# The half-needed eighth pass of a three-pass product, run as two 64-row passes of two groups

## The chip, the cores and the metric

The kernel runs on one core of one Trainium2 chip. The metric is the device time of one execution in microseconds (us).

## What is computed

The reference has three parts in a row. The first is a recurrent scan over 768 steps for 4 x 8 heads of 40 numbers. Its output, seen as 3072 rows of 320 numbers, goes through two dense parts:

```
x   = scan(r, k, v, w, a, b)                       # 3072 x 320
x2  = ((x @ w_a) * (x @ w_b)) @ w_out              # w_a, w_b 320 x 1536; w_out 1536 x 320
p   = probs / (sum(probs) + 1e-9)                  # 3072 x 4
out = sum over e of p[:, e] * (relu(x2 @ w1[e]) @ w2[e])   # 4 experts, w1 320 x 1024, w2 1024 x 320
```

Everything is float32. In the kernel the dense products take each operand as a high part (rounded to the narrower float type that the tensor engine multiplies fast) and a low part (what the rounding left), and add high x high, low x high and high x low.

## The kernel before, in words

**The scan** fills the first half of the time. Its matmuls (lines 214 to 375) come in several shapes: whole 128 x 128 weights, and in the inversion of triangular matrices also 32 x 32 and 64 x 64 blocks (lines 281, 292, 295, 303, 311), with whole ones between them. The change does not touch it.

**The dense parts** follow. A tile is 512 rows of x; there are 6 (NT). In the first part each tile runs 12 column groups of 128 columns (G1), and each group has two first products, with `wA` and with `wB`, whose results are multiplied. In the second part each of the 4 experts runs 6 tiles of 8 groups (G2), each group with one first product, whose result goes through relu. A first product (`first_product`, the matmul at line 847) writes 128 x 512 sums into one of four PSUM banks of `hps`. A second product (`second_product`, lines 855 to 857) turns a group's hidden values into 4 x 3 matmuls of 320 columns each, accumulated in `ops` over all groups of the tile.

**The eight passes.** The contraction has 320 rows: two blocks of 128 and a last one of 64. The host lays the last 64 rows of the weights into the third block twice, in partitions 0 to 63 and again in 64 to 127, and x likewise. Pass 2 multiplies this third block of the weights by the high part of x. In partitions 64 to 127 GpSimd has replaced the weights by their low part (lines 834 to 836), so this single pass carries high x high in the one half of the rows and low x high in the other. The other passes are two high x high, two low x high and two high x low. The eighth pass, (2, 1, 2) in `PASSES`, is high x low for the last 64 rows. It streams all 128 partitions, of which only those with the high part of the weights are needed.

**Order on the tensor engine.** It is written out by hand. In the first part a group's turn is: first product of `wA`, first product of `wB`, and then the second product of two groups earlier (LAG = 2). In the second part it is one first product and then the second product of two groups earlier; group 2 has no second product behind it, and group 3 has those of groups 0 and 1.

**Who waits for whom.** The last pass of a group raises `hf` (hidden full). In the second part ScalarE waits for it and writes the relu of the bank to `hh` (line 1026), VectorE then writes the low part to `hl` (line 1145), and the second product of this group waits for both. A first product waits until the group that used its bank four groups earlier has its `hh` and `hl`. In the first part ScalarE copies the `wA` bank (line 1008), VectorE multiplies it by the `wB` bank (line 1122), ScalarE rounds (line 1012), GpSimd writes the low part (line 1223). The weights are loaded by DMA, rounded by ScalarE (line 820) and split by GpSimd (`pool_job`), ahead of use. `wlo` tells that a group's weights are ready.

Of the kernel before, what the change touches and what calls it, by code (L numbers as in the profile page):

```python
# [5 lines left out]
F32 = mybir.dt.float32  # L6
F32R = mybir.dt.float32r
ALU = mybir.AluOpType
# [3 lines left out]
P = 128  # L12
# [8 lines left out]
HB = 64  # L21
# [25 lines left out]
NT = N // TT  # L47
# [4 lines left out]
G1 = F1 // P  # L52
G2 = F2 // P
# [5 lines left out]
def build(nc, wflat, w2, a2, kb2, rT, vT, vtok, wa, wb, wo, w1, w2e, dp, out):  # L59
# [4 lines left out]
    with top:  # L64
# [3 lines left out]
        def pair_of(name):  # L68
# [10 lines left out]
            hf=pair_of("half_full"), he=pair_of("half_free"),  # L79
# [24 lines left out]
        def both(name, shape):  # L104
# [40 lines left out]
        xh = [sb(dense, f"xh{i}", [P, KT, TT], F32R) for i in range(2)]  # L145
        xl = [sb(dense, f"xl{i}", [P, KT, TT], F32R) for i in range(2)]
        hh = sb(dense, "hh", [P, 4, TT], F32R)
        hl = sb(dense, "hl", [P, 4, TT], F32R)
        wA = sb(dense, "wA", [P, G1, 5, P], F32R)
        wB = sb(dense, "wB", [P, G1, 5, P], F32R)  # L150
# [18 lines left out]
        hps = top.enter_context(nc.psum_tensor("hps", [P, 4, TT], F32))  # L169
        ops = top.enter_context(nc.psum_tensor("ops", [P, QT, 512], F32))  # L170

        d = dict(
            raw=[sem(f"weights_loaded{i}") for i in range(RAWS)], whi=sem("weights_hi"), wlo=sem("weights_lo"),
            wmid=sem("weights_lo_but_last_rows"),
            xr=sem("x_tile_loaded"), xh=sem("x_hi"), xl=sem("x_lo"), dp=sem("probs_loaded"), pr=sem("probs_ready"),
            hf=sem("hidden_full"), acp=sem("a_copied"), abm=sem("ab_ready"), hh=sem("hidden_hi"), hl=sem("hidden_lo"),
            ou=sem("second_done"), xs=sem("x2_rows_ready"), xsd=sem("x2_dup_ready"), tf=sem("x2_turned"),
            x2=sem("x2_ready"), zero=sem("acc_zeroed"), acc=sem("acc_ready"), st=sem("out_stored"),
        )
# [602 lines left out]
        pos2 = {job: i for i, job in enumerate(jobs2)}  # L782
        TAIL = NJ2 - 2

        def w_slot(kind, f):
            if kind in "a1":
                return wA[:, f]
            if kind == "b":
                return wB[:, f]
            if kind == "o":  # L790
                return wO[:, f]
            return w2_of(f)
# [29 lines left out]
        def pool_job(pool, i, e):  # L822
            kind, f = (jobs1 if e is None else jobs2)[i]
            slot = i % RAWS
            pool.wait_ge(d["whi"], (i if e is None else NJ1 + NJ2 * e + i) + 1)
            w = w_slot(kind, f)
            sub = nc.gpsimd.tensor_tensor
            if kind in "ab1":
                r3 = raw[:, slot, :].rearrange("p (k c) -> p k c", k=3)
                sub(w[:, 3:5, :], r3[:, 0:2, :], w[:, 0:2, :].bitcast(F32), ALU.subtract).then_inc(d["wmid"], 1)  # L830

                ab_before = 2 * f + "ab".index(kind) if e is None else 2 * G1 + G2 * e + f
                pool.wait_ge(d["wmid"], ab_before + 1)
                sub(w[HB:P, 2, :], r3[HB:P, 2, :], w[HB:P, 2, :].bitcast(F32), ALU.subtract).then_inc(d["wlo"], 1)
                pool.wait_ge(d["wlo"], (i if e is None else NJ1 + NJ2 * e + i) + 1)
            else:
                sub(w[:, 1, :], raw[:, slot, 0:DM], w[:, 0, :].bitcast(F32), ALU.subtract).then_inc(d["wlo"], 1)

        PASSES = ((0, 0, 0), (1, 0, 1), (2, 0, 2), (3, 0, 0), (4, 0, 1), (0, 1, 0), (1, 1, 1), (2, 1, 2))

        def first_product(bank, w, par, some=range(8)):
            for q, (k, low, x) in enumerate(PASSES):
                if q not in some:
                    continue
                i = nc.tensor.matmul(hps[:, bank, :], w[:, k, :], (xl if low else xh)[par][:, x, :],  # L847
                                     start=(q == 0), stop=(q == len(PASSES) - 1))
            return i

        def second_product(f, groups, w):
            for q in range(QT):
# [31 lines left out]
        def pe_tile1(pe, t, par, fresh):  # L884

            pe.wait_ge(d["xh"], t + 1)
            if not fresh:
                pe.wait_ge(d["xl"], t + 1)
            for f in range(G1):
                g = G1 * t + f  # L890
                if fresh:
                    pe.wait_ge(d["wlo"], 3 * f + 2)
                if not (fresh and f < 2):
                    pe.wait_ge(d["acp"], g - 1)
                    pe.wait_ge(d["abm"], g - 1)
                if fresh and f == 0:

                    first_product(0, wA[:, f], par, range(5))
                    first_product(1, wB[:, f], par, range(5))
                    pe.wait_ge(d["xl"], 1)  # L900
                    first_product(0, wA[:, f], par, range(5, 8))
                    first_product(1, wB[:, f], par, range(5, 8)).then_inc(d["hf"], 1)
                else:
                    first_product((2 * f) % 4, wA[:, f], par)
                    first_product((2 * f + 1) % 4, wB[:, f], par).then_inc(d["hf"], 1)
                if not fresh and f < LAG:
                    pe_second1(pe, t - 1, G1 - LAG + f, False)
                if not fresh and f == LAG:
                    pe_turn(pe, t - 1)
                for k in second_at(f):  # L910
                    pe_second1(pe, t, k, fresh)
# [12 lines left out]
        def pe_tile2(pe, t, e, par, before):  # L924

            pe.wait_ge(d["xh"], NT + t + 1)
            if before is not None:
                pe.wait_ge(d["xl"], NT + t + 1)
            for f in range(G2):
                g = G1 * NT + G2 * t + f  # L930
                pe.wait_ge(d["wlo"], NJ1 + NJ2 * e + pos2[("1", f)] + 1)
                if before is None and f < 4:
                    pe.wait_ge(d["abm"], G1 * NT)
                else:
                    pe.wait_ge(d["hh"], g - 3)
                    pe.wait_ge(d["hl"], g - 3)
                if before is None and f == 0:
                    first_product(0, wA[:, f], par, range(5))
                    pe.wait_ge(d["xl"], NT + 1)
                    first_product(0, wA[:, f], par, range(5, 8)).then_inc(d["hf"], 1)  # L940
                else:
                    first_product(f % 4, wA[:, f], par).then_inc(d["hf"], 1)
                if before is not None and f < LAG:
                    pe_second2(pe, t - 1, before, G2 - LAG + f)
                for k in second_at(f):
                    pe_second2(pe, t, e, k)
# [31 lines left out]
        def act_split1(act, t, par, early):  # L978

            act.wait_ge(d["xr"], XDMAS * 16 * (t + 1))  # L980
            if not early:
                act.wait_ge(d["hf"], G1 * (t - 1))
            nc.scalar.activation(xh[par][:, :, :], xr[:, :, :], ACT.Copy).then_inc(d["xh"], 1)  # L983

        def act_split2(act, t, n, par):

            act.wait_ge(d["hf"], G1 * NT + G2 * (t - 1) if not (isinstance(t, int) and t == 0) else G1 * (NT - 1))
            nc.scalar.activation(xh[par][:, :, :], x2[:, :, bass.ds(n * TT, TT)], ACT.Copy).then_inc(d["xh"], 1)  # L988

        def act_rows(act, t):  # L990
# [11 lines left out]
        def act_tile1(act, t, par, early, split, jobs):  # L1002
            for f in range(G1):
                g = G1 * t + f
                act.wait_ge(d["hf"], g + 1)
                if not (early and f < 2):
                    act.wait_ge(d["abm"], g - 1)
                nc.scalar.activation(asb[:, f % 2, :], hps[:, (2 * f) % 4, :], ACT.Copy).then_inc(d["acp"], 1)  # L1008
                act.wait_ge(d["abm"], g + 1)
                if not (early and f < 4):  # L1010
                    act.wait_ge(d["ou"], g - 3)
                nc.scalar.activation(hh[:, f % 4, :], ab[:, f % 2, :], ACT.Copy).then_inc(d["hh"], 1)  # L1012
                jobs(f)
                if not early and f == 1:
                    act_rows(act, t - 1)
                if not early and f == 2:
                    act_x2(act, t - 1)
                if f == 4 and split:
                    act_split1(act, t + 1, 1 - par, early)

        def act_tile2(act, t, split, jobs):
            for f in range(G2):
                g = G1 * NT + G2 * t + f
                act.wait_ge(d["hf"], g + 1)
                act.wait_ge(d["ou"], g - 3)
                nc.scalar.activation(hh[:, f % 4, :], hps[:, f % 4, :], ACT.Relu).then_inc(d["hh"], 1)  # L1026
                jobs(f)
                if f == 3:
                    split()
# [200 lines left out]
        def _(pool):  # L1230
# [42 lines left out]
            def job(i, e):  # L1273
                pool_job(pool, i, e)
# [115 lines left out]
```

## Time and profile before

| what | value |
|---|---|
| median of 3 runs | 2185.33 us (2184.42 to 2185.36) |
| span of the profiled execution, first to last instruction | 2182.7 us |
| median of the runs less that span | 2.6 us |
| mean granted TensorE clock over the span | 0.980 |
| TensorE matmul busy (PE) | 2094.6 us, 96% of the span, 16840 matmuls |
| weight loads busy (PEld) | 1936.5 us, 89% |
| VectorE, ScalarE, GpSimd busy | 978.4, 643.1, 666.3 us |

PE is the tensor engine multiplying, PEld the same engine loading weights, which can run under a matmul. A matmul's time in the profile runs from its start to the end of its pipeline, so neighbouring matmuls overlap in the record: the distance between starts is the pace, not the duration. DVE is VectorE, ACT ScalarE, POOL GpSimd. Of the profiled execution the profile gives the span alone; the runs' times hold some microseconds around it.

### The profile page before, as it was taken

Reading aid. Unit: us, or ns where it says so; the run is one execution under the profiler, and the core shown is the slowest. Engines: PE = TensorE matmul, PEld = TensorE weight load, DVE = VectorE, ACT = ScalarE, POOL = GpSimd, SP = SyncE. Lnnn points to the kernel's source line nnn. Section 1 sums busy time; section 2 is a strip of 40 time slices with the busy share of each in tenths; the row PEclk is TensorE's granted clock in tenths of the full one; section 3 lists DMA queues with packets and bytes.
Section 4 is the critical chain, followed back from the end, with each engine's and each line's share of the span. In section 5 each row is a group of like instructions: output and inputs, shape, how many; then the busy total and the mean of one; then the engine's idle time right before and its main releaser. Section 6 shows DMA issues by size and latency. Waiting matters only on the chain.

```text
span 2182.7 us, 43033 instructions
## 1 busy us (share of the span) xinstructions
PE 2094.6 (96%) x16840; PEld 1936.5 (89%) x16840; DVE 978.4 (45%) x1618; ACT 643.1 (29%) x1479; POOL 666.3 (31%) x489
## 2 busy tenths in 40 slices
PE   2899999999999999999799999999999999999998
PEld 2899999999999999999688888888999999999998
DVE  6777776666777766676111111112222222222222
ACT  1233323333333323333342222232223223223221
POOL 5333223333332333332383322342013114114100
PEclk9699999999999999999799999999999999999999
DMA  3101222221012222210230000010001001001000
GB/s 84 50 23 40 57 60 59 60 59 55 20 47 57 59 59 59 60 51 23 78 96 15 15 1 29 0 47 7 1 5 49 1 0 53 0 0 39 24 22 26
DMA packets 46829, 81.35 MB, mean 37 GB/s; under 512 B 5615, under 2 KB 32240, under 8 KB 46688
## 3 DMA queue, kind: packets, MB, share of 16 engines
q1 hardware_dynamic: 46688, 79.19, 12.9%
q8 instruction: 122, 2.00, 0.4%
q14 instruction: 19, 0.16, 0.0%
HBM read 71.30 MB, written 7.87 MB: 36 GB/s over the span
## 4 chain that ended last, share of the span: by engine, by line
PE 88%; DVE 6%; issue 3%; POOL 1%; ACT 1%; DMA 1%; SPq 0%; DVEq 0%; ACTq 0%; POOLq 0%
PE hps L847 27%; PE ops L857 7%; PE ops L856 7%; PE ops L855 7%; PE half L272 6%; PE half L264 6%; PE wide L331 2%; PE wide L363 2%; PE wide L372 2%; PE small L219 2%; PE wide L329 2%; PE wide L375 2%; PE wide L248 2%; PE small L214 2%; PE small L215 2%
## 5 line engine op out<-in xcount | busy, mean ns | idle before, releaser
L847 PE MATMUL hps<-xh,wA 128*128 128x512 f32 x1320 | 349.5, 395 | 17.1 <-ACT xh L983 11.4
L1145 DVE SCALAR_TENSOR_TENSOR hl<-hps,hh 128x512 fp32r<-128x512 f32 x192 | 132.8, 692 | 494.7 <-ACT hh L1026 494.7
L847 PEld LDWEIGHTS hps<-xh,wA 128*128 128x128 f32 x1320 | 239.2, 189 | 54.7 <-issue 11.7
L1026 ACT ACTIVATE hh<-hps 128x512 fp32r<-128x512 f32 x192 | 115.0, 599 | 501.6 <-PE hps L847 501.6
L857 PE MATMUL ops<-wB,hl 128*128 128x320 f32 x768 | 237.3, 309 | 0.0
L856 PE MATMUL ops<-wB,hh 128*128 128x320 f32 x768 | 237.1, 309 | 0.0
L855 PE MATMUL ops<-wB,hh 128*128 128x320 f32 x768 | 236.5, 308 | 0.0
L847 PE MATMUL hps<-xl,wA 128*128 128x512 f32 x792 | 223.5, 391 | 0.0
L1216 POOL TENSOR_TENSOR xl<-x,xh 128x1536 fp32r<-128x1536 f32 x23 | 80.8, 3513 | 411.7 <-ACT xh L988 411.7
L272 PE MATMUL half<-zs,ttc 128*128 128x64 f32 x1536 | 198.2, 280 | 5.1 <-DVE zs L558 5.1
L1122 DVE TENSOR_TENSOR ab<-asb,hps 128x512 f32<-128x512 f32 x72 | 49.5, 688 | 327.8 <-ACT asb L1008 327.8
L272 PEld LDWEIGHTS half<-zs,ttc 128*128 128x128 f32 x1536 | 185.0, 195 | 8.1 <-DVE zs L558 5.6
L264 PE MATMUL half<-tf,nt 128*128 128x64 f32 x1536 | 187.2, 277 | 0.2 <-DVE tf L564 0.2
L264 PEld LDWEIGHTS half<-tf,nt 128*128 128x128 f32 x1536 | 180.4, 194 | 1.1 <-DVE tf L564 0.3
L847 PEld LDWEIGHTS hps<-xl,wA 128*128 128x128 f32 x792 | 149.5, 189 | 33.1 <-DVE xl L1195 0.3
L643 POOL TENSOR_TENSOR rvm<-rvm,masku 128x768 f32<-128x768 f32 x32 | 60.5, 1892 | 379.7 <-ACT rvm L445 379.7
L1223 POOL TENSOR_TENSOR hl<-ab,hh 128x512 fp32r<-128x512 f32 x72 | 93.2, 1295 | 232.9 <-ACT hh L1012 232.5
L855 PEld LDWEIGHTS ops<-wB,hh 128*128 128x128 f32 x768 | 144.2, 188 | 6.5
L856 PEld LDWEIGHTS ops<-wB,hh 128*128 128x128 f32 x768 | 144.2, 188 | 6.5
L857 PEld LDWEIGHTS ops<-wB,hl 128*128 128x128 f32 x768 | 144.2, 188 | 0.0
L643 POOL TENSOR_TENSOR ka<-ka,masku 128x768 f32<-128x768 f32 x32 | 58.1, 1816 | 239.4 <-ACT ka L445 239.4
L567 DVE STREAM_TRANSPOSE ttc<-tf 128x768 f32<-128x768 f32 x128 | 125.2, 978 | 4.4
(149 smaller groups left out, 3969.2 us busy)
## 6 DMA issues: line engine op xcount, KB each, us to landing
rw<-in_w SPq DMA_DIRECT2D x34, 312.0 KB
ra<-in_a SPq DMA_DIRECT2D x34, 312.0 KB
rkb<-in_kb SPq DMA_DIRECT2D x34, 312.0 KB
raw<-in_w SPq DMA_DIRECT2D x32, 192.0 KB, 2.3
raw<-in_w2e SPq DMA_DIRECT2D x32, 160.0 KB, 2.3
vk<-in_vtok SPq DMA_DIRECT2D x32, 120.0 KB, 3.0
wn<-in_wflat SPq DMA_DIRECT2D x16, 240.0 KB, 9.4
rt<-in_rT SPq DMA_DIRECT2D x32, 120.0 KB
```

The costliest lines, as they stand in the source:

```text
L264: i = mm(half[p][:, c * 64:c * 64 + 64], nt[p][:, c, :], upper(tf[u][p][:, c, :], v), start=True, stop=True)
L272: i = mm(half[p][:, c * 64:c * 64 + 64], ttc[p][:, c, :], zs[p][:, c, :], start=True, stop=True)
L567: nc.vector.transpose(flat(ttc[p][:, :, :]), flat(tf[u][p][:, :, :])).then_inc(s["tt"][p], 1)
L643: return nc.gpsimd.tensor_tensor(dst.rearrange("p (a c) t -> p a (c t)", a=2), dst.rearrange("p (a c) t -> p a (c t)", a=2), masku[:, :].u ...
L847: i = nc.tensor.matmul(hps[:, bank, :], w[:, k, :], (xl if low else xh)[par][:, x, :], start=(q == 0), stop=(q == len(PASSES) - 1))
L855: nc.tensor.matmul(o, hh[:, f % 4, cols], w[:, 0, :], start=(f == 0), stop=False)
L856: nc.tensor.matmul(o, hh[:, f % 4, cols], w[:, 1, :], start=False, stop=False)
L857: i = nc.tensor.matmul(o, hl[:, f % 4, cols], w[:, 0, :], start=False, stop=(f == groups - 1))
L1026: nc.scalar.activation(hh[:, f % 4, :], hps[:, f % 4, :], ACT.Relu).then_inc(d["hh"], 1)
L1145: nc.vector.scalar_tensor_tensor(out=hl[:, f % 4, :], in0=hps[:, f % 4, :], scalar=0.0, in1=hh[:, f % 4, :].bitcast(F32), op0=ALU.max, op1 ...
L1216: nc.gpsimd.tensor_tensor(xl[par][:, :, :], x2[:, :, bass.ds(n * TT, TT)], xh[par][:, :, :].bitcast(F32), ALU.subtract).then_inc(d["xl"], 1)
L1223: nc.gpsimd.tensor_tensor(hl[:, f % 4, :], ab[:, f % 2, :], hh[:, f % 4, :].bitcast(F32), ALU.subtract).then_inc(d["hl"], 1)
```

## The change

The eighth pass of each first product becomes a pass over 64 partitions only, and the eighth passes of two groups run one right after the other, one on partitions 0 to 63, the other on 64 to 127. In the first part the two are the `wA` and `wB` products of one group; in the second part they are those of an even group and the odd group after it, so that the even group's last pass is moved behind the seven passes of the odd one, and behind the second product in between. For this the operand of the second of the pair has its high and low halves exchanged: GpSimd writes the low part into the half that the side does not use. Every first product now raises `hf` itself, and the counts waited for change with that.

```diff
+        def side(kind, f):
+            return dict(a=0, b=1).get(kind, f % 2)
+
+        def half_of(i):
+            return slice(HB * i, HB * i + HB)
...
-                sub(w[HB:P, 2, :], r3[HB:P, 2, :], w[HB:P, 2, :].bitcast(F32), ALU.subtract).then_inc(d["wlo"], 1)
+                lo = half_of(1 - side(kind, f))
+                sub(w[lo, 2, :], r3[lo, 2, :], w[lo, 2, :].bitcast(F32), ALU.subtract).then_inc(d["wlo"], 1)
...
-        PASSES = ((0, 0, 0), (1, 0, 1), (2, 0, 2), (3, 0, 0), (4, 0, 1), (0, 1, 0), (1, 1, 1), (2, 1, 2))
-
-        def first_product(bank, w, par, some=range(8)):
+        PASSES = ((0, 0, 0), (1, 0, 1), (2, 0, 2), (3, 0, 0), (4, 0, 1), (0, 1, 0), (1, 1, 1))
+
+        def first_product(bank, w, par, some=range(len(PASSES))):
             for q, (k, low, x) in enumerate(PASSES):
                 if q not in some:
                     continue
-                i = nc.tensor.matmul(hps[:, bank, :], w[:, k, :], (xl if low else xh)[par][:, x, :],
-                                     start=(q == 0), stop=(q == len(PASSES) - 1))
-            return i
+                nc.tensor.matmul(hps[:, bank, :], w[:, k, :], (xl if low else xh)[par][:, x, :],
+                                 start=(q == 0), stop=False)
+
+        def last_rows(banks, ws, par):
+            for i, (bank, w) in enumerate(zip(banks, ws)):
+                nc.tensor.matmul(hps[:, bank, :], w[half_of(i), 2, :], xl[par][half_of(i), 2, :],
+                                 start=False, stop=True).then_inc(d["hf"], 1)
...
                 else:
                     first_product((2 * f) % 4, wA[:, f], par)
-                    first_product((2 * f + 1) % 4, wB[:, f], par).then_inc(d["hf"], 1)
+                    first_product((2 * f + 1) % 4, wB[:, f], par)
+                last_rows(((2 * f) % 4, (2 * f + 1) % 4), (wA[:, f], wB[:, f]), par)
...
                 else:
-                    first_product(f % 4, wA[:, f], par).then_inc(d["hf"], 1)
+                    first_product(f % 4, wA[:, f], par)
+                if f % 2:
+                    last_rows(((f - 1) % 4, f % 4), (wA[:, f - 1], wA[:, f]), par)
...
-                act.wait_ge(d["hf"], g + 1)
+                act.wait_ge(d["hf"], 2 * g + 2)
...
-                act.wait_ge(d["hf"], g + 1)
+                act.wait_ge(d["hf"], G1 * NT + g + 1)
```

## Rows read from the trace of the kernel before

**Rows 1.** Busy time by stretch, dense parts; last three columns clock, DMA share, GB/s

```profile
core 0: us, PE busy (x) PEld busy (x) DVE busy (x) ACT busy (x) POOL busy (x), PEclk, DMA share, GB/s
1145.00:1480.00 335.00, 334.72 (x1769) 296.33 (x1767) 49.72 (x80) 95.22 (x155) 107.57 (x87) 1.00 0.06 17
...
1500.00:2182.00 682.00, 676.90 (x3777) 614.35 (x3775) 176.30 (x284) 163.04 (x258) 127.29 (x95) 1.00 0.06 18
```

**Rows 2.** PE's waits in the dense parts: us in total, times, longest

```profile
PE hps L847 <- POOL wB L834: 3.1, 3, 1.5
PE hps L847 <- ACT xh L988: 2.6, 1, 2.6
PE ops L881 <- DVE xs L1108: 1.7, 1, 1.7
```

**Rows 3.** Timeline, PE, first dense tile: start us, us, what, idle before

```profile
1118.44 1.42 PE L847 MATMUL hps<-xh,wA 128*128 128x512 f32 x5 [0.44 <-POOL wB L834]
```

**Rows 4.** Groups by line, PE, high-part passes of the first products: busy us, mean ns

```profile
L847 PE MATMUL hps<-xh,wA 128*128 128x512 f32 x1320 | 349.5, 395 | 17.1 <-ACT xh L983 11.4 <-POOL wB L834 3.1 <-ACT xh L988 2.6
...
L847 PE MATMUL hps<-xh,wB 128*128 128x512 f32 x360 | 94.3, 392 | 0.0
```

**Rows 5.** Timeline, one group of the second part, all engines

```profile
1607.71 1.30 PE L847 MATMUL hps<-xh,wA 128*128 128x512 f32 x5
1607.99 0.60 ACT L1026 ACTIVATE hh<-hps 128x512 fp32r<-128x512 f32 x1 [3.00 <-PE hps L847]
...
1608.72 0.69 DVE L1145 SCALAR_TENSOR_TENSOR hl<-hps,hh 128x512 fp32r<-128x512 f32 x1 [0.41 <-ACT hh L1026]
1608.85 0.84 PE L847 MATMUL hps<-xl,wA 128*128 128x512 f32 x3
1609.30 0.19 PEld L855 LDWEIGHTS ops<-wB,hh 128*128 128x128 f32 x1
1609.53 0.30 PE L855 MATMUL ops<-wB,hh 128*128 128x320 f32 x1
...
1609.67 0.31 PE L856 MATMUL ops<-wB,hh 128*128 128x320 f32 x1
```

**Rows 6.** Timeline, scan, from whole passes to 64-row passes

```profile
452.57 0.28 PE L331 MATMUL wide<-rt,vt 128*128 128x128 f32 x1
452.78 0.13 PEld L303 LDWEIGHTS half<-tf,nt 64*64 64x64 f32 x1
452.78 0.27 PE L303 MATMUL half<-tf,nt 64*64 64x64 f32 x1
```

**Rows 7.** Timeline, scan, from 64-row passes back to whole ones

```profile
454.17 0.22 PE L303 MATMUL half<-tf,nt 64*64 64x64 f32 x1
454.32 0.19 PEld L219 LDWEIGHTS small<-rhs,tf 128*128 128x128 f32 x1
```

**Rows 8.** Timeline, scan, a switch where only the rows change

```profile
457.00 0.27 PE L354 MATMUL wide<-ident,ut 128*40 128x128 f32 x1
457.20 0.10 PEld L357 LDWEIGHTS small<-ident,st 40*40 40x40 f32 x1 [0.21 <-issue]
```

**Rows 9.** Timeline, scan, first whole pass behind a switch

```profile
411.94 0.19 PEld L248 LDWEIGHTS wide<-kb,aab 128*128 128x128 f32 x1
411.94 0.38 PE L248 MATMUL wide<-kb,aab 128*128 128x128 f32 x1
```

**Rows 10.** Line L248, all its matmuls: ns min/median/max, first and last start

```profile
L248 PE MATMUL wide<-kb,aab x384: 274/275/579, 40.8 to 975.2; 128*128 128x128 f32 x192
```

**Rows 11.** Timeline, scan, 32-row passes on separate blocks

```profile
448.57 0.11 PEld L292 LDWEIGHTS half<-z,ttc 32*32 32x32 f32 x2
448.57 0.22 PE L292 MATMUL half<-z,ttc 32*32 32x32 f32 x2
448.58 0.10 PEld L295 LDWEIGHTS half<-ttc,z 32*32 32x32 f32 x1
448.58 0.21 PE L295 MATMUL half<-ttc,z 32*32 32x32 f32 x1
...
448.62 0.20 PE L292 MATMUL half<-z,ttc 32*32 32x32 f32 x2
```

More of the change, by code:

```diff
@@ L900, in pe_tile1 @@
                     pe.wait_ge(d["xl"], 1)
-                    first_product(0, wA[:, f], par, range(5, 8))
-                    first_product(1, wB[:, f], par, range(5, 8)).then_inc(d["hf"], 1)
+                    first_product(0, wA[:, f], par, range(5, 7))
+                    first_product(1, wB[:, f], par, range(5, 7))
                 else:
                     first_product((2 * f) % 4, wA[:, f], par)
-                    first_product((2 * f + 1) % 4, wB[:, f], par).then_inc(d["hf"], 1)
+                    first_product((2 * f + 1) % 4, wB[:, f], par)
+                last_rows(((2 * f) % 4, (2 * f + 1) % 4), (wA[:, f], wB[:, f]), par)
                 if not fresh and f < LAG:
@@ L939, in pe_tile2 @@
                     pe.wait_ge(d["xl"], NT + 1)
-                    first_product(0, wA[:, f], par, range(5, 8)).then_inc(d["hf"], 1)
+                    first_product(0, wA[:, f], par, range(5, 7))
                 else:
-                    first_product(f % 4, wA[:, f], par).then_inc(d["hf"], 1)
+                    first_product(f % 4, wA[:, f], par)
+                if f % 2:
+                    last_rows(((f - 1) % 4, f % 4), (wA[:, f - 1], wA[:, f]), par)
                 if before is not None and f < LAG:
@@ L981, in act_split1 @@
             if not early:
-                act.wait_ge(d["hf"], G1 * (t - 1))
+                act.wait_ge(d["hf"], 2 * G1 * (t - 1))
             nc.scalar.activation(xh[par][:, :, :], xr[:, :, :], ACT.Copy).then_inc(d["xh"], 1)
         def act_split2(act, t, n, par):
-            act.wait_ge(d["hf"], G1 * NT + G2 * (t - 1) if not (isinstance(t, int) and t == 0) else G1 * (NT - 1))
+            act.wait_ge(d["hf"], 2 * G1 * NT + G2 * (t - 1) if not (isinstance(t, int) and t == 0) else 2 * G1 * (NT - 1))
             nc.scalar.activation(xh[par][:, :, :], x2[:, :, bass.ds(n * TT, TT)], ACT.Copy).then_inc(d["xh"], 1)
```

## The prediction

> **What bounds the kernel now.** I read the busy time by stretch first. In the dense parts, which alone change, the tensor engine is busy for 334.72 of 335 us in a stretch of the first part and for 676.90 of 682 in the second, at full granted clock, while VectorE, ScalarE and GpSimd are busy for at most a third [rows 1]. Then the waits of the tensor engine: behind the start there are five in 1100 us, three for weights split by GpSimd (3.1 us) and one each at the change from the first to the second part, for VectorE's rows and for ScalarE's rounded tile [rows 2]. So nothing else sets the end here: what the change takes out of or puts into the tensor engine's stream goes into the time one for one. The timeline of one group gives the prices in that stream [rows 5]. Eight passes take from 1607.71 to 1609.53, 0.2275 us each from start to start, and a pass of a second product 0.14 to 0.15. The weights of a pass cost nothing of their own: those of line 855 begin at 1609.30, while the eighth pass still streams. Last I looked in the scan, where whole passes and passes over 64 or 32 rows follow each other, for what a change between the two costs.
>
> **How often.** The high-part passes are 1320 + 360 = 1680 [rows 4], five to a group, so there are 336 first products and 168 pairs: 72 in the first part, 96 in the second.
>
> **What is removed.** Per pair two whole passes, 2 x 0.2275 = 0.455 us. If two 64-row passes could be slipped in like any other pass and ran at the same time, the pair would take the place of one whole pass: a gain of 0.22 us per pair.
>
> **What is added: two changes of the array's shape per pair.** In front of the pair the array goes from 128 rows to 64, behind it back to 128. The scan shows what happens there. The last whole pass of line 331 starts at 452.57 and lasts 0.28, to 452.85, and the weights of the first 64-row pass begin at 452.78 [rows 6]: not under the running pass, as in the dense parts, but 0.07 before its recorded end. On the way back the last 64-row pass ends at 454.17 + 0.22 = 454.39 and the whole weights begin at 454.32, again 0.07 before [rows 7]. Where only the rows change (128 to 40, with 40 columns before and after) it is 457.27 against 457.20, the same 0.07 [rows 8]. So what counts is the change of rows by itself, in either direction, whatever the width. The Trainium skill, TensorEngine Tiling (Array Packing), Tiling Modes, Key Properties, has this as a rule: a change of tiling mode drains the engine, a change of tile within a mode does not; the trace agrees, with 0.07 us in each of the three pairs of rows, and by the rule alone the sum would have the same sign.
>
> The second half of the price is that the weights are now loaded with nothing over them. The first whole pass behind such a switch takes 0.38 us [rows 9] where the line's median is 0.275 [rows 10]: 0.10 more, with 128 columns of weights as here.
>
> **Do the two 64-row passes run together?** The 32-row passes of lines 292 and 295 do. Two weight loads fit into 0.11 us where one takes 0.10, two passes into 0.22 where one takes 0.21, and the next round of three begins 0.05 after the first [rows 11]; each starts some 0.01 behind the other. But there each of them writes other PSUM partitions, and here both write all 128, in two banks. The bounds are 0.01 us from one start to the next, as in those rows, and 0.2275, as for two whole passes. I take 0.01, because rows 11 are the only ones with separate row blocks. The skill's page TensorE: Matmul & The Clock Gate, Part 3 (The mechanism), says that passes on separate row groups start about 4 ns apart, and gives a speed-up of 3.07 for four of them with 512 columns; no run here shows that for full width, and by it the sum stays as it is below, against the larger one of the third rival.
>
> **The sum for one pair**, from the start of the last whole pass (0):
>
> - Before: the two eighth passes start at 0.23 and 0.455, the second product at 0.68, and its first pass ends at 0.68 + 0.30 = 0.98 [rows 5].
> - After: the whole pass ends at 0.39 [rows 4]; the first half weights begin 0.07 before, at 0.32; that pass ends at 0.32 + 0.10 + 0.39 = 0.81, the other at 0.82; the weights of the second product begin at 0.75, and its first pass ends at 0.75 + 0.10 + 0.31 = 1.16.
>
> The difference is 0.18 us lost per pair: two switches at 0.20 each, less 0.22 gained. Over 168 pairs that is 30.2 us. Some of it is hidden in the first tile, where the tensor engine waits three times for weights; the last of these waits is in front of the eighth group (1118.44, 0.44 us) [rows 2, 3]. The seven pairs ahead of it cost 7 x 0.18 = 1.3, of which I count 1.0 as hidden (bounds 0 and 1.3). The rest is 29.2 us.
>
> **Edits that I cost at nothing.** GpSimd's low part of 64 rows goes to the other half: the same size, and it is ahead of use apart from those three waits. The second signal of a pair changes counts only; ScalarE waits for the pair in the first part as it did for the group. In the second part the even group's last pass moves behind a second product and seven passes. Its results are due later: after the pair, the tensor engine runs twelve passes of a second product (12 x 0.145 = 1.74) and seven of a first (1.59), 3.3 us, before it wants `hl` of the even group. ScalarE began 0.12 us behind the end of the last pass, took 0.60, and VectorE 0.69 some 0.13 later [rows 5]: 1.55 us. The cover is 1.8 us; without it each of the 96 pairs would pay what is missing. The odd group comes 0.60 to 0.69 us later and is wanted another 3.3 us later. Behind ScalarE's `hf` wait stand the rounding of the next tile (after group 3) and weight jobs, which are due a tile later; VectorE's sum of the last tile stands behind `hl` of group 1, and group 0's second product, which waits for it, comes only after groups 2 and 3. No DMA moves.
>
> The sum stands against the profiled span: 2182.7 + 29.2 = 2211.9. The runs' median is 2.6 above the span, so 2214.5.
>
> **The rivals.**
>
> - *The switch does not drain here, and the passes run together.* The pair then takes the place of one pass: 0.215 us gained x 168 = 36 us, 2149. For it speaks that loads of the dense parts do begin under a running pass [rows 5]; against it, rows 6 to 8. It decides where a switch costs less than 0.11 us in place of 0.20. This is the rival on the other side: 8 in 100.
> - *A 64-row pass of these operands runs as a whole pass*, with empty rows and no switch: two passes as before, 2185. The rows with switches are of the scan's full float type, the dense operands of the other. With it goes the case that only one of the two switches drains (0.20 - 0.22, about 3 us gained). Together 11 in 100.
> - *The passes drain and run one after the other.* The second ends 0.22 later: 0.40 x 168 less 1 = 66 us, 2251.5. For it: both write all PSUM partitions. 10 in 100.
> - *They run together, but the two loads follow one another*, 0.10 later: 0.28 x 168 less 1 = 46 us, 2231. Rows 11 speak against it, but for 32 columns. 9 in 100.
>
> **How the numbers follow.** The sum as worked out has 62 in 100. A rounding of 0.01 in each of its four steps is 0.03 to 0.04 per pair, some 6 us, so by itself it lies between 2207 and 2222. The last two rivals are slower as well: 81 in 100 for slower. About 0.2% (4.4 us) is what a measurement here can tell from no change; 11 in 100 lie within, 8 are faster. The range takes in the sum and the two slower rivals, from 2200 to 2253, and leaves out the rest.
>
> **What the profile after would show.** At each pair, the weights of the first 64-row pass begin some 0.07 us before the recorded end of the whole pass in front, not 0.2 us earlier; the second pass starts about 0.01 behind the first; the weights of the second product begin 0.07 before the end of the pair. Two groups of the second part take 16 x 0.2275 + 24 x 0.145 = 7.1 us before and 0.18 more after; no new wait for `hh` or `hl` appears. I am wrong if the half weights load under the whole pass (faster), if the second pass starts some 0.23 behind the first (slower still), or if the tensor engine waits for ScalarE or VectorE in the second part.

## The result, and the profile after

| | us | to before |
|---|---|---|
| before, median of 4 runs | 2184.88 (2184.28 to 2185.36) | |
| after, median of 4 runs | 2212.77 (2211.59 to 2213.48) | 1.0133, 95% interval 1.0121 to 1.0145 |
| predicted | 2214.5 (2200 to 2253) | |

The kernel became 27.9 us slower, 1.3%. The span went from 2182.7 to 2211.2 us, 28.5 more.

Busy time by stretch of the kernel after, dense parts, with the columns of [rows 1]:

```profile
core 0: us, PE busy (x) PEld busy (x) DVE busy (x) ACT busy (x) POOL busy (x), PEclk, DMA share, GB/s
1150.00:1490.00 340.00, 340.00 (x1746) 276.01 (x1745) 48.47 (x75) 94.35 (x153) 106.03 (x86) 1.00 0.06 17
1510.00:2210.00 700.00, 695.37 (x3788) 591.00 (x3786) 168.37 (x284) 151.54 (x258) 129.82 (x95) 1.00 0.06 17
```

The tensor engine is as full as before, at the same clock. But its weight loads are now busy for 276 of 340 us where it was 296 of 335: there are gaps in the loading that a full PE column does not show, since a pass counts as busy until its pipeline is empty. The waits of the tensor engine in the dense parts:

```profile
PE hps L854 <- ACT xh L997: 11.3, 1, 11.3
PE hps L854 <- POOL wB L841: 3.1, 2, 2.2
PE hps L854 <- ACT xh L1002: 2.6, 1, 2.6
PE ops L892 <- DVE xs L1122: 1.7, 1, 1.7
```

The first is the start of the dense parts; the others answer to [rows 2]. There is no new wait for `hh` or `hl`. So the time went into the stream itself. Timeline of one pair in the second part (all engines; x2 are two instructions merged):

```profile
1623.40 0.61 PE L854 MATMUL hps<-xl,wA 128*128 128x512 f32 x2
1623.94 0.19 PEld L859 LDWEIGHTS hps<-xl,wA 64*128 64x128 f32 x2 [0.35 <-issue]
1623.94 0.50 PE L859 MATMUL hps<-xl,wA 64*128 64x512 f32 x2
1624.37 0.19 PEld L866 LDWEIGHTS ops<-wB,hh 128*128 128x128 f32 x1 [0.24 <-issue]
1624.37 0.42 PE L866 MATMUL ops<-wB,hh 128*128 128x320 f32 x1
...
1624.62 0.31 PE L867 MATMUL ops<-wB,hh 128*128 128x320 f32 x1
```

The last whole pass ends at 1623.40 + 0.61 = 1624.01, and the weights of the 64-row passes begin at 1623.94: 0.07 before its end, as in [rows 6]. Both loads together take 0.19 and both passes 0.50, the time of one each: they do run together. A pass of 512 columns usually takes 0.39, so 0.11 of the 0.50 is its own weight load with nothing over it. The pair ends at 1624.44, the next weights begin 0.07 before that, and the first pass behind takes 0.42 in place of 0.31. Both switches are there at the predicted price. Line 859 in full (ns min/median/max, first and last start; then what the engine was idle for before it, in us and times):

```profile
L859 PE MATMUL hps<-xl,wA x264: 492/498/502, 1082.4 to 2199.4; 64*128 64x512 f32 x132
...
  issue: 59.2, 168
```

The weight loader stood idle 168 times in front of a pair, 59.2 us in all, 0.35 each, and never for another engine. The spread of these passes, 492 to 502 ns, shows that no pair escapes; the 72 on `wB`, in the same view, lie between 491 and 502.

### The profile page after: what moved, and what is told of

It is laid out like the page before. It is cut to its first block, busy times and chain, and to the rows that moved or that the text cites. A ratio compares the mean times of both kernels' runs of the same rounds, so it can differ in the third digit from the quotient of the medians.

```text
span 2211.2 us, 43117 instructions
## 1 busy us (share of the span) xinstructions
PE 2123.1 (96%) x16840; PEld 1890.9 (86%) x16840; DVE 970.5 (44%) x1618; ACT 631.1 (29%) x1479; POOL 665.6 (30%) x489
## 4 chain that ended last, share of the span: by engine, by line
PE 88%; DVE 6%; issue 3%; POOL 1%; ACT 1%; DMA 0%; SPq 0%; DVEq 0%; ACTq 0%; POOLq 0%
PE hps L854 24%; PE ops L866 8%; PE ops L868 7%; PE ops L867 7%; PE half L272 6%; PE half L264 6%; PE hps L859 3%; PE wide L331 2%; PE wide L363 2%; PE wide L372 2%; PE wide L329 2%; PE small L219 2%; PE wide L375 2%; PE small L214 2%; PE small L215 2%
## 5 line engine op out<-in xcount | busy, mean ns | idle before, releaser
L1159 DVE SCALAR_TENSOR_TENSOR hl<-hps,hh 128x512 fp32r<-128x512 f32 x192 | 125.2, 687 | 529.4 <-ACT hh L1040 523.1
L1040 ACT ACTIVATE hh<-hps 128x512 fp32r<-128x512 f32 x192 | 105.9, 595 | 544.0 <-PE hps L859 544.0
L866 PE MATMUL ops<-wB,hh 128*128 128x320 f32 x768 | 247.0, 322 | 0.0
L867 PE MATMUL ops<-wB,hh 128*128 128x320 f32 x768 | 236.6, 308 | 0.0
L854 PE MATMUL hps<-xl,wA 128*128 128x512 f32 x528 | 163.4, 391 | 0.0
L854 PEld LDWEIGHTS hps<-xl,wA 128*128 128x128 f32 x528 | 99.7, 189 | 22.6
```

What stands on the lines that cost most here:

```text
L866: nc.tensor.matmul(o, hh[:, f % 4, cols], w[:, 0, :], start=(f == 0), stop=False)
L867: nc.tensor.matmul(o, hh[:, f % 4, cols], w[:, 1, :], start=False, stop=False)
L1159: nc.vector.scalar_tensor_tensor(out=hl[:, f % 4, :], in0=hps[:, f % 4, :], scalar=0.0, in1=hh[:, f % 4, :].bitcast(F32), op0=ALU.max, op1 ...
```

## The experiments

Each ratio is against runs of the kernel before, made beside it on the same chip.

**The order alone.** The eighth passes in their new places, but whole.

```diff
-                nc.tensor.matmul(hps[:, bank, :], w[half_of(i), 2, :], xl[par][half_of(i), 2, :],
+                nc.tensor.matmul(hps[:, bank, :], w[:, 2, :], xl[par][:, 2, :],
```

> The eighth passes stay in the new order, two one behind the other, but stream all 128 rows. Theory (the two changes of the array's rows cost about 0.20 us each, the order nothing): as before the change, 2185 us, within 2. Rival (the later results of the even group, or the moved signals, cost the time): the 16 us of the second part stay, about 2201 or more.

Measured: 2183.76 us, ratio 0.9995 (0.9985 to 1.0004). Timeline of PE at the same place of a tile:

```profile
1622.00 0.61 PE L854 MATMUL hps<-xl,wA 128*128 128x512 f32 x2
1622.45 0.62 PE L859 MATMUL hps<-xl,wA 128*128 128x512 f32 x2
1622.90 0.30 PE L866 MATMUL ops<-wB,hh 128*128 128x320 f32 x1
```

The passes follow at 0.225 to 0.23 and the second product directly behind. Later results of the even group cost nothing that can be measured (the interval is 3 us down and 1 up); the loss belongs to the 64-row shape.

**Both on the same rows.** The halves are not exchanged, and both passes of a pair use partitions 0 to 63.

```diff
-            return dict(a=0, b=1).get(kind, f % 2)
+            return 0
...
-                nc.tensor.matmul(hps[:, bank, :], w[half_of(i), 2, :], xl[par][half_of(i), 2, :],
+                nc.tensor.matmul(hps[:, bank, :], w[half_of(0), 2, :], xl[par][half_of(0), 2, :],
```

> Both 64-row passes of a pair on partitions 0 to 63, the weights laid out for it. Theory (on separate halves the second pass costs almost nothing): it now starts a full pass, 0.22 to 0.23 us, behind the first, so 168 x 0.22 = 37 us more than the changed kernel, about 2250. Rival (the passes do not really run together, and what is lost in the change is the second pass): no difference, 2213.

Measured: 2250.55 us, ratio 1.0300 (1.0278 to 1.0322); against the 1.0133 of the change that is 0.0167 x 2184.9 = 36 us more, 37 were expected. Timeline:

```profile
1621.17 0.29 PEld L859 LDWEIGHTS hps<-xl,wA 64*128 64x128 f32 x2 [0.35 <-issue]
1621.17 0.73 PE L859 MATMUL hps<-xl,wA 64*128 64x512 f32 x2
...
1621.83 0.19 PEld L866 LDWEIGHTS ops<-wB,hh 128*128 128x128 f32 x1 [0.36 <-issue]
```

The two passes now take 0.73 in place of 0.50, and the next weights begin 0.66 after the first in place of 0.43: 0.23 x 168 = 39 us. The halves do what they are for. The switches stay: the idle in front of the loads is the same 0.35.

**One of the two.** The second 64-row pass is left out: one product of each pair lacks high x low of its last 64 rows. (Its seventh pass moves ahead of the remaining one, so that its sum can be closed.)

```diff
-            for i, (bank, w) in enumerate(zip(banks, ws)):
-                nc.tensor.matmul(hps[:, bank, :], w[half_of(i), 2, :], xl[par][half_of(i), 2, :],
-                                 start=False, stop=True).then_inc(d["hf"], 1)
+            nc.tensor.matmul(hps[:, banks[1], :], ws[1][:, 1, :], xl[par][:, 1, :], start=False, stop=True)
+            nc.tensor.matmul(hps[:, banks[0], :], ws[0][half_of(0), 2, :], xl[par][half_of(0), 2, :],
+                             start=False, stop=True).then_inc(d["hf"], 2)
```

> The second 64-row pass of each pair is left out, so one product of each pair lacks high x low of its last 64 rows; both signals are raised by the first. Theory: the second pass costs 0.003 us, so 0.5 us less than the changed kernel, about 2212. Rival (the second pass has a price of its own): up to 168 x 0.23 = 38 us less, 2175.

Measured: 2214.35 us, ratio 1.0137 (1.0119 to 1.0154). Taking out 168 passes of 512 columns saves nothing that can be measured, where the rival had 38 us and the interval is some 4 us to either side: the second of two passes on separate halves is free.

**No eighth pass.** Seven passes; high x low of the last 64 rows is missing everywhere.

```diff
-        PASSES = ((0, 0, 0), (1, 0, 1), (2, 0, 2), (3, 0, 0), (4, 0, 1), (0, 1, 0), (1, 1, 1))
+        PASSES = ((0, 0, 0), (1, 0, 1), (2, 0, 2), (3, 0, 0), (4, 0, 1), (0, 1, 0))
...
-            for i, (bank, w) in enumerate(zip(banks, ws)):
-                nc.tensor.matmul(hps[:, bank, :], w[half_of(i), 2, :], xl[par][half_of(i), 2, :],
+            for bank, w in zip(banks, ws):
+                nc.tensor.matmul(hps[:, bank, :], w[:, 1, :], xl[par][:, 1, :],
```

> All eighth passes are left out (high x low of the last 64 rows is missing in every first product); the seventh passes of a pair stand where the 64-row passes stood. Theory (the tensor engine alone sets the time): 2 x 0.2275 x 168 = 76 us less than before the change, 2108; the 64-row pair of the changed kernel then costs 104 us, 0.62 us each, of which 0.23 is the streaming and 0.40 the two switches. Rival (ScalarE or VectorE become the bound when the passes go): less is saved, above 2120.

Measured: 2108.94 us, ratio 0.9653 (0.9635 to 0.9672), 76.7 us less than the 2185.67 beside it. Nothing else becomes the bound, so the stream's prices can be read off: two whole passes cost 76.7 / 168 = 0.46 us, the 64-row pair (27.9 + 76.7) / 168 = 0.62, of which 0.23 streams. The two switches together cost 0.40.

**One part at a time.** The other part has whole passes in the new order.

```diff
+        def last_whole(banks, ws, par):
+            for bank, w in zip(banks, ws):
+                nc.tensor.matmul(hps[:, bank, :], w[:, 2, :], xl[par][:, 2, :],
+                                 start=False, stop=True).then_inc(d["hf"], 1)
...
-                    last_rows(((f - 1) % 4, f % 4), (wA[:, f - 1], wA[:, f]), par)
+                    last_whole(((f - 1) % 4, f % 4), (wA[:, f - 1], wA[:, f]), par)
```

That is the kernel with 64-row pairs in the first part alone; the other one exchanges the call in the first part.

> 64-row pairs in the first dense part alone (72 pairs); the second part has whole eighth passes in the new order. Theory (a fixed price per pair, 0.17 us by the changed kernel's trace): 72 x 0.17 = 12 us more than before the change, 2197. Rival (the loss comes with the moved order of the second part): about 2185 plus what the first tile's waits add, or 2201 and more.

> 64-row pairs in the second dense part alone (96 pairs); the first part has whole eighth passes. Theory: 96 x 0.17 = 16 us more than before the change, 2201; with the first part alone it adds up to the whole change. Rival (the loss sits in the first part and its first tile): about 2185.

Measured: 2194.12 us, ratio 1.0042 (1.0026 to 1.0058), for the first part, and 2202.55 us, ratio 1.0078 (1.0059 to 1.0096), for the second: about 9 and 17 us for 72 and 96 pairs, where 12 and 16 were expected; the first interval reaches from 6 to 13 us. Within the intervals the loss is spread as the pairs are, and 0.0042 + 0.0078 makes up the 0.0133 of the whole.

**Four to a switch.** If the price is per switch, more 64-row passes behind each should pay. In the first part four banks are filled in two groups; the four last passes then go on the halves 0, 1, 0, 1. The second part stays whole.

```diff
-                nc.tensor.matmul(hps[:, bank, :], w[half_of(i), 2, :], xl[par][half_of(i), 2, :],
+                nc.tensor.matmul(hps[:, bank, :], w[half_of(i % 2), 2, :], xl[par][half_of(i % 2), 2, :],
...
-                last_rows(((2 * f) % 4, (2 * f + 1) % 4), (wA[:, f], wB[:, f]), par)
+                if f % 2:
+                    last_rows(range(4), (wA[:, f - 1], wB[:, f - 1], wA[:, f], wB[:, f]), par)
```

> First part: the 64-row passes of four products (two groups) together, on the halves 0, 1, 0, 1, so half as many switches for the same 64-row passes; second part: whole passes. Theory (the price is per switch): 36 times 0.40 + 2 x 0.2275 in place of 4 x 0.2275, that is 36 x -0.055 = -2 us against before the change, 2183. Rival (the price is per 64-row pass): as with pairs, 2197. Between them, if the weights of the second round are not loaded under the first: 36 x 0.05 = 2 us more than before, 2187.

Measured: 2225.64 us, ratio 1.0193 (1.0179 to 1.0207): 42 us slower than before, worse than either expectation. The waits of PE in the first part (us, times, longest):

```profile
PE hps L854 <- POOL wB L841: 14.3, 6, 4.5
PE ops L871 <- ACT x L1020: 14.0, 5, 3.4
...
PE ops L897 <- DVE xs L1128: 5.1, 6, 1.7
```

Weights in the first tile are waited for 14.3 us in place of 3.1, and there is a new wait of some 3 us per tile for ScalarE's copy of the last tile's turned result. In ScalarE's order that copy stands behind its work on group 2, whose products now end together with those of group 3. With VectorE's rows (5.1 in place of 1.7) and one new wait of 1.4 us the new waits are 30 of the 42 us. The other 12 are in the stream itself. Busy time, clock and DMA of the first tile and of the five behind it (columns of [rows 1]), first in the kernel before, then in this one, and last the stretch behind one of the new waits:

```profile
1077.90:1145.50 67.60, 64.52 (x312) 55.33 (x313) 9.95 (x15) 29.90 (x59) 54.75 (x68) 0.96 0.37 108
1145.50:1485.60 340.10, 335.72 (x1778) 297.12 (x1776) 50.56 (x81) 98.41 (x158) 109.07 (x88) 1.00 0.06 17
```

```profile
1075.80:1159.20 83.40, 69.12 (x312) 55.01 (x313) 9.10 (x12) 28.61 (x58) 53.13 (x67) 0.92 0.30 88
1159.20:1526.00 366.80, 344.00 (x1778) 287.80 (x1776) 50.55 (x83) 95.40 (x160) 109.67 (x89) 0.98 0.06 16
...
1182.00:1185.50 3.50, 3.42 (x14) 3.46 (x15) 0.69 (x1) 1.05 (x2) 1.79 (x2) 0.57 0.02 5
```

The same 2090 matmuls keep PE busy for 12.9 us more, and the granted clock of both stretches is lower, 0.92 and 0.98 in place of 0.96 and 1.00. Behind the wait that ends at 1182.08 (2.7 us) it was 0.57, so for the most part at the lower level. Here a wait cost more than its length. Where nothing is waited for, the timeline of PE shows what a switch of four costs:

```profile
1156.71 0.49 PE L859 MATMUL hps<-xl,wA 64*128 64x512 f32 x1
1156.72 0.49 PE L859 MATMUL hps<-xl,wB 64*128 64x512 f32 x1
1157.05 0.39 PE L859 MATMUL hps<-xl,wA 64*128 64x512 f32 x1
1157.05 0.39 PE L859 MATMUL hps<-xl,wB 64*128 64x512 f32 x1
...
1159.24 1.32 PE L854 MATMUL hps<-xh,wA 128*128 128x512 f32 x5
...
1164.23 1.30 PE L854 MATMUL hps<-xh,wA 128*128 128x512 f32 x5
...
1167.49 0.49 PE L859 MATMUL hps<-xl,wA 64*128 64x512 f32 x1
```

The second round starts 0.34 behind the first (0.11 load and 0.23 streaming) and takes the plain 0.39: its weights load under the first. Two groups take 1167.49 - 1156.71 = 10.78 us. In the kernel before, two groups of the first part, without a wait in them, take the same 1179.22 - 1168.44 = 10.78:

```profile
1168.44 1.30 PE L847 MATMUL hps<-xh,wA 128*128 128x512 f32 x5
...
1179.22 1.30 PE L847 MATMUL hps<-xh,wA 128*128 128x512 f32 x5
```

So the switch pair is paid for, no more; 0.055 less was expected. In the group behind the four passes the high-part passes go slower: from start to start its two fives take 1.16 and 1.15 us (from 1159.24 and 1160.86) where those of before take 1.13 and 1.14 (from 1168.44 and 1170.25). That uses up what the switch saves; why stays open. The expected size was wrong for the whole kernel through waits that the new order made and the lower clock behind them, and by these 0.05 us for the switch.

The same in both parts, the second part with its second products four groups behind (in the tile loop the products of groups 0 to 3, their last passes, then the second products of the tile before, and so on; weight jobs and VectorE's sum follow that order):

```diff
-                if f % 2:
-                    last_rows(((f - 1) % 4, f % 4), (wA[:, f - 1], wA[:, f]), par)
-                if before is not None and f < LAG:
-                    pe_second2(pe, t - 1, before, G2 - LAG + f)
-                for k in second_at(f):
-                    pe_second2(pe, t, e, k)
+                if f % 4 == 3:
+                    last_rows(range(4), [wA[:, f - 3 + i] for i in range(4)], par)
+                if before is not None and f == 3:
+                    for k in range(4, 8):
+                        pe_second2(pe, t - 1, before, k)
+                if f == 7:
+                    for k in range(4):
+                        pe_second2(pe, t, e, k)
```

> Four 64-row passes to a switch in both parts (84 times); in the second part the second products of four groups follow four first products, four groups later than before. Theory: 84 x -0.055 = -4.6 us against before the change, plus about 1.5 us for one wait in the very first tile of the second part: 2182. Rival (price per 64-row pass): 2213. Rival (the later second products make the tensor engine wait for hidden values): 24 tiles with a wait each, 2190 or more.

Measured: 2221.64 us, ratio 1.0179 (1.0164 to 1.0194), far above the 2182 expected. It has the same new waits in the first part as the kernel before it; a tile of its second part takes 28.53 us, below the 28.73 of before. Three kernels take this apart: the second part so and the first whole; the first part mended as well, with whole passes in its first tile and the copy one group earlier; and the new order of the second part with whole passes.

```diff
+                if fresh:
+                    last_whole(((2 * f) % 4, (2 * f + 1) % 4), (wA[:, f], wB[:, f]), par)
+                elif f % 2:
+                    last_rows(range(4), (wA[:, f - 1], wB[:, f - 1], wA[:, f], wB[:, f]), par)
...
-                if not early and f == 1:
+                if not early and f == 0:
                     act_rows(act, t - 1)
-                if not early and f == 2:
+                if not early and f == 1:
                     act_x2(act, t - 1)
```

> The second part of the kernel with four passes to a switch (48 switch pairs, its tiles took 28.53 us there against 28.73 before the change); the first part with whole eighth passes. Theory (the loss of the four-to-a-switch kernels was all in new waits of the first part: for ScalarE's transposed rows, for weights in the first tile): 24 x -0.20 us, plus up to 3 us at the start and end of the part, so 2 to 5 us below before the change, 2180 to 2183. Rival (the price is per 64-row pass): 2201 or more.

> As the kernel before it in this call, and the first part too has four passes to a switch, except in its first tile, with ScalarE's and VectorE's turning of the last tile one group earlier, so that it is not waited for. Theory (waits, not switches, made the first part slow): its tiles take 66.05 us as before the change, in place of 69.5 to 71, and the time is that of the kernel before it, 2180 to 2183. Rival (in the first part four to a switch has a price of its own): 5 tiles x 5 us more, 2206.

> The order of the second part with four groups, but whole eighth passes and no switch; the first part whole as well. It tells what of 28.53 against 28.73 us a tile comes from the 64-row passes. Theory (two switches of 0.20 and two streamings of 0.23 in place of four, -0.055 for each four, 2.6 us in all, and the rest from the order): 28.65 a tile, 2 to 3 us more than with 64-row passes, 2183 to 2186. Rival (all of it comes from the order): as with 64-row passes.

| four groups together | us | ratio to before |
|---|---|---|
| second part 64-row, first whole | 2181.22 | 0.9992 (0.9983 to 1.0001) |
| both parts 64-row, first mended | 2181.15 | 0.9989 (0.9980 to 0.9998) |
| order alone, all whole | 2184.37 | 1.0005 (0.9996 to 1.0014) |

The mended kernel is the only one whose interval lies below 1: 0.11% faster than before, at the edge of what can be measured, and not to be told from the one with the second part alone. All three came out as expected. Its waits in the dense parts hold neither the copy nor more than 2.9 us of weights:

```profile
PE hps L854 <- POOL wB L841: 2.9, 3, 1.4
...
PE ops L897 <- DVE xs L1132: 1.7, 1, 1.7
PE ops L871 <- POOL hl L1247: 1.4, 1, 1.4
PE hps L854 <- ACT hh L1050: 1.3, 1, 1.3
```

Its first part gains nothing: the five tiles behind the first take 341.30 us (340.10 before), with 1.4 of it the new wait for `hl`:

```profile
1143.70:1485.00 341.30, 335.62 (x1778) 281.02 (x1776) 51.52 (x81) 94.76 (x156) 106.82 (x86) 1.00 0.05 16
```

Half a tile of the second part, from the first pass of one four groups to that of the next, first in the mended kernel, then in the one with whole passes:

```profile
1594.43 1.32 PE L854 MATMUL hps<-xh,wA 128*128 128x512 f32 x5
...
1600.89 0.73 PE L859 MATMUL hps<-xl,wA 64*128 64x512 f32 x4
1608.70 1.32 PE L854 MATMUL hps<-xh,wA 128*128 128x512 f32 x5
```

```profile
1593.87 1.32 PE L854 MATMUL hps<-xh,wA 128*128 128x512 f32 x5
...
1595.48 1.29 PE L854 MATMUL hps<-xh,wA 128*128 128x512 f32 x5
...
1600.24 1.07 PE L864 MATMUL hps<-xl,wA 128*128 128x512 f32 x4
1608.19 1.32 PE L854 MATMUL hps<-xh,wA 128*128 128x512 f32 x5
```

14.27 against 14.32: the four 64-row passes and their switches are 0.05 us cheaper than four whole passes, as worked out (0.055), 2.4 us over the 48 of the second part. Half of what the mended kernel wins in a tile of the second part is thus not from the passes but from the order, as expected (2 x 14.32 = 28.64 for a tile, 28.65 expected); the rival, by which all of it is from the order, falls by these 0.05 us in the trace. In the runs' time the two kernels' intervals overlap.

## Why the prediction was right

- **The stream sets the time.** Held: with the eighth passes left out the time falls by their full price, 0.46 us a pair.
- **0.07 us, the drain at each change of rows.** Held, for 512 columns and the dense operands' type too: 0.35 us idle of the weight loader in front of all 168 pairs, and 38.9 us in 159 times, 0.24 each, in front of the second products behind them. That a change drains does not yet give the sign, against what the prediction says of the rule: below 0.11 us a switch, half of the 0.22 gained, the kernel would have been faster. The sign comes from the price.
- **0.10 us of weights with nothing over them.** Held: 0.50 against 0.39, and 0.42 against 0.31.
- **The second pass 0.01 behind the first.** Held: two take 0.50 (the trace's own starts are 3 to 4 ns apart in all 168 pairs). The rivals that let loads or passes follow one another are out; passes that follow one another are what the run with both on the same rows shows, 36 us more. Out is also the rival by which 64-row passes run as whole ones without a switch: it had 2185.
- **0.18 lost per pair.** 28.5 us of span over 168 pairs are 0.17. The rounding was mine: I took 0.30 for the first pass of the second product, the recorded length of one; its usual 0.31 makes 0.99 in place of 0.98 on the side of before. Two groups of the second part show the step. Timeline of PE, first of the kernel before, one group apart, then of the kernel after, two groups apart:

```profile
1602.28 1.32 PE L847 MATMUL hps<-xh,wA 128*128 128x512 f32 x5
...
1605.87 1.32 PE L847 MATMUL hps<-xh,wA 128*128 128x512 f32 x5
```

```profile
1609.30 1.32 PE L854 MATMUL hps<-xh,wA 128*128 128x512 f32 x5
...
1616.66 1.32 PE L854 MATMUL hps<-xh,wA 128*128 128x512 f32 x5
```

  2 x 3.59 = 7.18 became 7.36.

- **1.0 us hidden in the first tile.** Failed, as a term of small size. The waits for weights add up to 3.1 us after as before, so they took in none of the seven pairs' time; one of them grew to 2.2 us. From its first pass to that of the second tile the first tile takes 1147.62 - 1077.30 = 70.3 us, before 1145.53 - 1077.87 = 67.7: 2.7 more, of which its 12 pairs are 2.0. Busy time, clock and DMA of the stretch behind that wait, in the kernel after and then in the kernel before:

```profile
1093.70:1097.00 3.30, 3.24 (x9) 2.60 (x10) 0.00 (x0) 1.31 (x3) 3.07 (x5) 0.64 0.45 117
1097.00:1100.00 3.00, 3.00 (x13) 2.09 (x12) 0.04 (x1) 1.12 (x2) 2.84 (x5) 0.83 0.35 98
```

```profile
1094.30:1097.50 3.20, 3.13 (x14) 2.59 (x15) 0.00 (x0) 1.45 (x3) 2.96 (x5) 1.00 0.42 116
```

  The granted clock was 0.64 and 0.83 behind the longer wait, so partly at the lower of its two levels (1.2 in place of 2.4 GHz), and 1.00 behind the wait of 1.5 us before. The time beyond the pairs goes with that; that the longer wait caused the lower clock is read from this one execution, not tried.
- **How close the total came** is partly luck. Against 2214.5 predicted the runs gave 2212.77. The sum had 0.01 us too much per pair (1.6 in all, outside the first tile) and 1.5 us too little in the first tile, which nearly cancel. The dense parts also began 0.6 us earlier in the profiled execution (1077.30 and 1077.87), and its run lies 1.7 us above its span (2212.88 and 2211.2), not 2.6.
- **Edits at nothing.** Held: the order alone measures 0.9995.
- **The faster rival** asked for a switch below 0.11 us; the runs give 0.40 for two.

## What to carry to other kernels

Half-height passes are not half price: on separate halves two of them cost one whole pass, but each change between whole and half rows costs what the pipeline and an uncovered weight load cost, here 0.20 us, nearly the 0.23 of a whole pass of 512 columns. Count switches, not passes: two passes to a switch pair lost 0.17 us, four won 0.05 in the second part and nothing in the first. And when passes are gathered to save switches, look for what waits for the last of the gathered results: here that cost 40 us, in waits and in the lower clock behind them, until the copies behind it were moved and the first tile, which runs on late weights, was left whole. (The two were mended together; what each gave was not run by itself.)

## What the runs showed that I had not expected

Inside the 64-row shape the weights of the next pass on the same rows load under the running one (second round 0.39 us, no idle), so only the first round of a gathered set pays for its load. And the order of the second part with four groups in a row is faster by itself: 14.32 us for half a tile with whole passes, where four groups before took 4 x 3.59 = 14.36. The trace shows nothing that waits in either, but it shows where the time is: the five high-part passes of a first product take 1.32 us where a second product stands in front of them (1602.28, 1605.87 and 1593.87 above) and 1.30 directly behind another first product ([rows 5], and 1595.48 above). Seven of a tile's eight first products stood behind a second product before, two of eight do in the order of four, and five times 0.02 is the 0.1 us that a tile wins. Why the passes are slower there stays open; in the runs' time it does not show (ratio 1.0005).
